# A logit table kept a partition at a time and loaded ahead of the soft experts, with a shorter way to the slots

**Profile.** The page is one execution under the profiler, slowest core; times in us unless marked ns, Lnnn a source line. Parts: engine busy times, 40 slices in busy tenths (PEclk is TensorE's granted clock), DMA queues, the critical chain, the costliest instruction groups (busy, mean ns, idle before and its releaser), DMA issues.

```text
span 423.7 us, 9451 instructions
## 1 busy us (share of the span) xinstructions
PE 363.5 (86%) x3885; PEld 315.5 (74%) x3885; DVE 233.2 (55%) x523; ACT 161.2 (38%) x331; POOL 116.1 (27%) x139
## 2 busy tenths in 40 slices
PE   5899999999999966899999999979799969019970
PEld 5788888888888856599999999969798924004450
DVE  6666677678686854575755657554646140041261
ACT  1344355345346530364544565434243110013250
POOL 2875446587297515000101101010101010000000
PEclk9999999999999995999999999989989967757986
DMA  7798999896364002899858655444435599930038
GB/s 142 166 249 226 276 236 230 180 239 131 67 146 97 30 22 74 243 292 380 301 171 323 228 175 158 149 152 150 152 121 172 166 375 384 354 107 2 2 138 310
DMA packets 115132, 79.61 MB, mean 188 GB/s; under 512 B 84638, under 2 KB 108463, under 8 KB 115088
## 3 DMA queue, kind: packets, MB, share of 16 engines
q1 hardware_dynamic: 106288, 72.62, 58.4%
q10 hardware_dynamic: 6752, 3.67, 3.2%
q0 software_dynamic: 2048, 2.70, 1.8%
HBM read 68.15 MB, written 13.51 MB: 193 GB/s over the span
## 4 chain that ended last, share of the span: by engine, by line
PE 77%; DVE 8%; DMA 7%; issue 3%; ACT 2%; DVEq 0%; POOL 0%; SPq 0%; POOLq 0%; ACTq 0%
PE bank L1565 16%; PE bank L1525 14%; PE bank L1348 6%; DMA bT_area<-slot_logits 6%; PE bank L1373 5%; PE bank L1379 5%; PE bank L1282 3%; PE bank L1368 3%; PE bank L1621 3%; PE bank L1273 2%; PE bank L1292 2%; PE bank L1313 2%; PE bank L1475 2%; PE bank L1600 2%; PE bank L1302 2%
## 5 line engine op out<-in xcount | busy, mean ns | idle before, releaser
L645 POOL DMA_INDIRECT slot_logits<-Lg,idu x16 | 15.3, 955 | 158.9 <-DVE Lg L1131 156.4
L1525 PE MATMUL bank<-xgTp_low,w1p_high 128*128 128x224 f32 x192 | 53.5, 279 | 1.6 <-DVE xgTp_low L1110 1.6
L1565 PE MATMUL bank<-hTp_high,w2p_low 128*128 128x224 f32 x192 | 54.7, 285 | 0.0
L1565 PE MATMUL bank<-hTp_low,w2p_high 128*128 128x224 f32 x192 | 54.0, 281 | 0.0
L1565 PE MATMUL bank<-hTp_high,w2p_high 128*128 128x224 f32 x192 | 53.9, 281 | 0.0
L1525 PE MATMUL bank<-xgTp_high,w1p_low 128*128 128x224 f32 x192 | 52.7, 274 | 0.0
L1525 PE MATMUL bank<-xgTp_high,w1p_high 128*128 128x224 f32 x192 | 52.6, 274 | 0.0
L1110 DVE TENSOR_TENSOR w2p_low<-w2s,w2p_high 128x1536 fp32r<-128x1536 f32 x16 | 28.1, 1754 | 36.7 <-ACT w2p_high L708 36.7
L1029 DVE TENSOR_TENSOR am<-bank,upper 128x512 f32<-128x512 f32 x48 | 30.9, 685 | 27.7 <-PE bank L1348 27.5
L1525 PEld LDWEIGHTS bank<-xgTp_low,w1p_high 128*128 128x128 f32 x192 | 36.9, 192 | 2.4 <-DVE xgTp_low L1110 1.8
L1565 PEld LDWEIGHTS bank<-hTp_high,w2p_low 128*128 128x128 f32 x192 | 38.4, 200 | 0.0
(11 more groups left out here) (225 smaller groups left out, 745.1 us busy)
## 6 DMA issues: line engine op xcount, KB each, us to landing
w1s<-in_moe_w_dram SPq DMA_DIRECT2D x8, 1536.0 KB, 6.6
w2s<-in_moe_w_dram SPq DMA_DIRECT2D x8, 1536.0 KB, 7.0
home<-in_moe_w_dram SPq DMA_DIRECT2D x6, 1536.0 KB, 13.1
rin<-in_r_dram SPq DMA_DIRECT2D x24, 192.0 KB, 3.7
kin<-in_k_dram SPq DMA_DIRECT2D x24, 192.0 KB, 4.8
vin<-in_v_dram SPq DMA_DIRECT2D x24, 192.0 KB, 3.8
out_dram<-home SPq DMA_DIRECT2D x12, 384.0 KB, 4.7
w1s<-in_moe_w_dram SPq DMA_DIRECT2D x6, 512.0 KB, 5.3
```

Source lines behind the costliest of these rows:

```text
L645: g.indirect_dma_start(out=l_d, out_offset=bass.IndirectOffsetOnAxis(ap=idu[e % 2][j][0:n, :], axis=0), in_=Lg[0:n, j, e, :], in_offset=No ...
L1525: last = T.matmul(bank[2 + f // 2][:, (f % 2) * T1:(f % 2 + 1) * T1], w1p[part_w][:, kk, f * P:(f + 1) * P], xgTp[part_x][:, kk, :], start ...
L1565: last = T.matmul(out_y, w2p[part_w][:, f, kk * P:(kk + 1) * P], hTp[part_h][:, f, :], start=(f == 0 and i == 0), stop=(f == NF - 1 and i ...
```

**Timings so far.**

| | before |
| --- | --- |
| median of 3 runs | 426.23 us |
| the profiled execution's own time | 425.4 us |
| its span | 423.7 us |
| PE busy | 363.5 us (86%) |
| DVE, ACT, POOL busy | 233.2, 161.2, 116.1 us |
| HBM over the span | 193 GB/s |
| chain that ended last | PE 77%, DVE 8%, DMA 7%, issue 3%, ACT 2% |
| granted PE clock, 350 to 360, 360 to 380, 380 to 403 us | 0.74, 0.64, 0.87 |
| DMA share in the same three stretches | 1.04, 0.78, 0.01 |

**Computes.**

```python
# x: 3072 rows (4 x 768) of 384 from the linear attention
do_compute = x @ w_skip > 0                      # rows that no expert takes stay as they are
e_idx = argmax(x[do_compute] @ w_gate)           # one of 8 experts a row, gate_w its probability
y[mask] = gate_w * (relu(xc[mask] @ w1[e]) @ w2[e])
x[do_compute] = xc + y

logits = x @ phi                                 # 3072 x 32: 8 experts of 4 slots
d = exp(logits - logits.max(0)); d /= d.sum(0) + 1e-9
slot_input = d.T @ x                             # 32 x 384
slot_out[4e:4e+4] = relu(slot_input[4e:4e+4] @ w1[e]) @ w2[e]
c = exp(logits - logits.max(1)); c /= c.sum(1) + 1e-9
out = c @ slot_out                               # 3072 x 384
```

**Patch.**

- The logit table in DRAM holds row `24 p + t` for partition p and tile t, instead of `128 t + p`. A partition's 24 logits of 32 lie in one piece of 3072 bytes, both when the table is stored and when it is read back. The indices of the indirect DMAs follow from the changed iota.
- ScalarE issues the table's load before its first soft expert, not after the first soft expert's ReLU. The softmax over slots on VectorE and ScalarE, and the turning of its tiles on TensorE, move one soft expert later.
- The slot sums are turned by the fold matrix in three matmuls (`ssb` as the weights), instead of being folded, divided and transposed. The division by the sum of `d` moves behind the soft experts' second matmul (`osb`).
- Logits, their exponentials and slot sums of experts 0 to 3 are no longer put after the sixth block of an expert's first matmul but after all eight; their PSUM place is the bank of the last third of y, and the waits on it come before that third.
- The last routed expert's first two thirds are turned back and added while its last third is multiplied; the last third has a bank of its own.
- The two runs of 8 warm-up matmuls before the first slot sums have 3 each, and SyncE no longer waits for that sum before it asks for the third expert's weights.

```diff
-    l_tiles = l_d.rearrange("(t p) s -> p t s", p=P)
+    l_tiles = l_d.rearrange("(p t) s -> p t s", t=NT)
...
-            iota("tok", 0, [[C, NT]], 1)
+            iota("tok", 0, [[1, NT]], NT)
...
             sp.dma_start(l_tiles, Lm).then_inc(ld_st, 16)
-            sp.wait_ge(S0_mm, 1)
...
+                if n == RAW:
+                    sp.wait_ge(S0_mm, 1)
                 if n - RAW < 3:
                     load_soft(sp, n - RAW)
...
             nc.scalar.activation(S0s[:, :], S0s[:, :], ACT.Copy, scale=mexp[:, 0:1]).then_inc(S0_scaled, 1)
 
+            for i in range(2):
+                act.wait_ge(l_scat[i], 32 * (E // 2))
+            act.dma_start(cc, l_tiles).then_inc(lt_in, 16)
...
                 nc.scalar.activation(hs[e % 2], bank[2 + e % 2][:, 0:F // 4], ACT.Relu).then_inc(hs_ready, 1)
-                if e == 0:
-                    for i in range(2):
-                        act.wait_ge(l_scat[i], 32 * (E // 2))
-                    act.dma_start(cc, l_tiles).then_inc(lt_in, 16)
-                if e == 1:
+                if e == 2:
                     act.wait_ge(csub_ready, 1)
                     nc.scalar.activation(cc, cc, ACT.Exp).then_inc(c_ready, 1)
...
-            dve.wait_ge(sfold_mm, 1)
-            link(V.tensor_scalar_add(den[:, :], bank[1][0:NSL, DM:DM + 1], EPS))
-            link(V.reciprocal(srec[:, :], den[:, :]))
-            V.tensor_scalar(sn, bank[1][0:NSL, 0:DM], srec[:, 0:1], None, ALU.mult).then_inc(sn_ready, 1)
             dve.wait_ge(slT_mm, 1)
-            V.tensor_copy(slT[:, :, :], bank[5][:, 0:KD * NSL].rearrange("p (k s) -> p k s", s=NSL)).then_inc(slT_ready, 1)
+            V.tensor_copy(slT[:, :, :], bank[1][:, 0:KD * NSL].rearrange("p (k s) -> p k s", s=NSL)).then_inc(slT_ready, 1)
...
                 if e == 0:
+                    dve.wait_ge(den_mm, 1)
+                    link(V.tensor_scalar_add(den[:, :], bank[0][:, 0:1], EPS))
+                    link(V.reciprocal(srec[:, :], den[:, :]))
+                if e == 1:
 
                     dve.wait_ge(lt_in, 16)
...
-            V.tensor_copy(osb, bank[7][:, 0:DM]).then_inc(osb_ready, 1)
+            V.tensor_scalar(osb, bank[7][:, 0:DM], srec[:, 0:1], None, ALU.mult).then_inc(osb_ready, 1)
...
-            warm_up(WARM, bank[5])
+            warm_up(WARM_SHORT, bank[5])
...
-                    if f == 5 and e in (MAX_AT, BACK_AT, SUM_AT):
-                        pe.wait_ge(y2_ready, 2 * e)
-                        if e == MAX_AT:
-                            logits_T(0)
...
+                if e == MAX_AT:
+                    logits_T(0)
+                elif e == BACK_AT:
+                    exp_T(0)
+                elif e == SUM_AT:
+                    slot_sum(0, bank[7]).then_inc(SA_mm, 1)
...
+                        if e == E - 1 and kk == KD - 1 and f == 4:
+
+                            pe.wait_ge(yc_ready, 2 * e + 1)
+                            pe.wait_ge(y2_ready, 2 * e)
+                            pe.wait_ge(h_lo, 4 * E)
+                            back_T((0, 1)).then_inc(y7_mm, 1)
+                            slot_L(e, (0, 1))
...
-            T.matmul(bank[1][0:NSL, 0:DM + 1], fold[:, 0:NSL], ssb[:, :], start=True, stop=True).then_inc(sfold_mm, 1)
-            pe.wait_ge(sn_ready, 1)
             for kk in range(KD):
-                last = T.transpose(bank[5][:, kk * NSL:(kk + 1) * NSL], sn[:, kk * P:(kk + 1) * P], ident[0:NSL, 0:NSL])
+                last = T.matmul(bank[1][:, kk * NSL:(kk + 1) * NSL], ssb[:, kk * P:(kk + 1) * P], fold[:, 0:NSL],
+                                start=True, stop=True)
             last.then_inc(slT_mm, 1)
+            T.matmul(bank[0][:, 0:1], fold[:, :], ssb[:, DM:DM + 1], start=True, stop=True).then_inc(den_mm, 1)
...
-                if e >= 2:
-                    quad_T(e - 2)
+                if e >= 3:
+                    quad_T(e - 3)
                 if e >= 1:
                     down(e - 1)
+            quad_T(G4 - 1)
             down(E - 1)
```

More of the change, by code:

```diff
@@ L67, in bass_linear_attention__top1_moe__soft_moe_kernel @@
     WARM = 8
-    WARM_ROWS = 32
+    WARM_SHORT = 3
     BLANK = 2
@@ L221, in bass_linear_attention__top1_moe__soft_moe_kernel @@
         ssb = sb("ssb", [P, DM + 1])
-        den = sb("den", [NSL, 1])
-        srec = sb("srec", [NSL, 1])
+        den = sb("den", [P, 1])
+        srec = sb("srec", [P, 1])
         slT = sb("slT", [P, KD, NSL])
@@ L229, in bass_linear_attention__top1_moe__soft_moe_kernel @@
         hm = [carve_low(NF, NSL) for _ in range(2)]
-        sn = carve_low(1, DM)[0:NSL, 0, :]
         osb = carve_low(1, DM)[:, 0, :]
@@ L340, in bass_linear_attention__top1_moe__soft_moe_kernel @@
         yb_mm = sem("yb_mm")
+        y7_mm = sem("y7_mm")
         l_mm = sem("l_mm")
@@ L366, in bass_linear_attention__top1_moe__soft_moe_kernel @@
         ssb_ready = sem("ssb_ready")
-        sfold_mm = sem("sfold_mm")
-        sn_ready = sem("sn_ready")
+        den_mm = sem("den_mm")
         slT_mm = sem("slT_mm")
@@ L459, in p_L, with p_third @@
             return of[0:(P, T1B)[j], DM:DM + NSL]
+        def p_third(j):
+            return bank[6][0:(P, T1B)[j], j * P:(j + 1) * P]
         def p_lgT(g):
-            return (bank[0], bank[4])[g][:, 0:T1]
+            return (bank[7][:, 2 * P:2 * P + T1], bank[4][:, 0:T1])[g]
         def p_dB(g, j):
-            return (bank[0], bank[5])[g][0:(P, T1B)[j], j * P:(j + 1) * P]
+            at = (2 + j, j)[g] * P
+            return (bank[7], bank[5])[g][0:(P, T1B)[j], at:at + P]
         def load_piece(eng, n, mat, i):
@@ L852, in quad_high, with copy_cT @@
                                      ACT.Copy).then_inc(c_hi, 1)
+            def copy_cT(g):
+                act.wait_ge(cT_mm, g + 1)
+                nc.scalar.activation(parts_c[:, 4 * g:4 * g + 4, :], bank[g % 2][:, :].rearrange("p (t q) -> p t q", q=P),
+                                     ACT.Copy).then_inc(cT_ready, 1)
             for e in range(E):
@@ L869, in _ @@
                         quad_high(g)
-                if e >= 2:
[L871 to L876, removed]
+                if e >= 3:
+                    copy_cT(e - 3)
+                    if e - 1 < G4:
+                        quad_high(e - 1)
+            copy_cT(G4 - 1)
             act.wait_ge(orep_mm, 1)
@@ L1132, in slot_logits, with add_cols @@
                                            ALU.mult, ALU.add).then_inc(lr_ready, 1)
+            def add_cols(e, j, lo, hi, y):
+                row = xg[0:(P, T1B)[j], e, j, :]
+                return V.scalar_tensor_tensor(row[:, lo:hi], y, row[:, GC:GC + 1], row[:, lo:hi], ALU.mult, ALU.add)
             def add_rows(e, j):
-                n = (P, T1B)[j]
-                row = xg[0:n, e, j, :]
                 dve.wait_ge(yb_mm, e + 1)
-                V.scalar_tensor_tensor(row[:, 0:DM], bank[j][0:n, 0:DM], row[:, GC:GC + 1], row[:, 0:DM],
-                                       ALU.mult, ALU.add).then_inc(y2_ready, 1)
+                add_cols(e, j, 0, DM, bank[j][0:(P, T1B)[j], 0:DM]).then_inc(y2_ready, 1)
             def row_max(g, name):
@@ L1187, in _ @@
                     w1_low(e + 1)
+            dve.wait_ge(y7_mm, 1)
+            for j in range(2):
+                add_cols(E - 1, j, 0, 2 * P, bank[j][0:(P, T1B)[j], 0:2 * P])
             slot_logits(E - 1)
@@ L1193, in _ @@
             V.tensor_tensor(M["0B"][:, :], M["0A"][:, :], M["B"][:, :], ALU.max).then_inc(m0_ready, 1)
-            add_rows(E - 1, 0)
-            add_rows(E - 1, 1)
+            dve.wait_ge(yb_mm, E)
+            for j in range(2):
+                add_cols(E - 1, j, 2 * P, DM, p_third(j)).then_inc(y2_ready, 1)
             dve.wait_ge(m_row, 1)
@@ L1239, in _ @@
                         quad_low(g)
-                if e >= 2 and e < G4:
-                    quad_low(e)
+                if e >= 3 and e - 1 < G4:
+                    quad_low(e - 1)
             dve.wait_ge(O_mm, E)
-            V.tensor_copy(osb, bank[7][:, 0:DM]).then_inc(osb_ready, 1)
+            V.tensor_scalar(osb, bank[7][:, 0:DM], srec[:, 0:1], None, ALU.mult).then_inc(osb_ready, 1)
             dve.wait_ge(s_hi, 1)
@@ L1462, in _, with back_T, slot_L @@
             last.then_inc(S0_mm, 1)
-            def y_back(e):
[L1466 to L1477, removed]
+            def back_T(kks, last_third=False):
+                for kk in kks:
+                    for j, n in ((0, P), (1, T1B)):
+                        to = p_third(j) if last_third else bank[j][0:n, kk * P:(kk + 1) * P]
+                        last = T.transpose(to, yTs[:, kk, j * P:j * P + n], ident[:, :])
+                return last
+            def slot_L(e, kks):
+                for kk in kks:
+                    for j, n in ((0, P), (1, T1B)):
+                        last = T.matmul(p_L(e, j), yTs[:, kk, j * P:j * P + n], wg[:, kk, NG:NG + NSL],
+                                        start=(kk == 0), stop=(kk == KD - 1))
+                return last
```

(21 more changed lines are left out.)

**Effect.** New time over old: 0.9179, so faster.

The changed kernel took 391.24 us (median of 4 runs, 389.02 to 391.75) against 425.79 us for the kernel before on the same chip (425.04 to 426.35): a ratio of 0.9179, with a 95% interval of 0.9139 to 0.9220. The forecast was 401.7 us, 396.5 to 408.0: the way was right, and the gain of 34.5 us was 10 us larger than the 24.5 us foretold. The profiled execution's span fell from 423.7 to 389.9 us.

What follows compares the result with a forecast made beforehand. The soft experts decide, where TensorE waits behind the logit table's read: gains of 19.9, 1.5, 2.4, 1.5 and 2 us make 27.3 us, less 2.8 us given back, for 401.7 us, range 396.5 to 408.0.

Steps and rivals of the forecast that it cites:

- the 19.9 us of idle time: Soft experts: TensorE's wait for the softmax over slots, behind the logit table's read; nearly the whole 19.9 us goes.
- three first matmuls: Soft experts: TensorE stands idle for 19.92 us after only three first matmuls.
- The mechanism: Logit table's read, 23.33 us: its 128-byte pieces take turns with the weights' far longer ones in the full queues.
- The read's start and length: Logit table's read: about 5 us with 3072-byte pieces, starting some 8 us earlier.
- the stalls in the routed experts, put at 2 us: Routed experts: the 0.76 us stall at the maximum and its like at two other experts go, 2 us.
- The work after the wait, put at 1.5 us: Soft experts: work after the wait begins at half clock; without the wait about 1.5 us more goes.
- The give-back of 2.8 us: Soft experts: 2.8 us given back, as VectorE's softmax holds up masks and the last weights land late.
- the last weights landing near 370 us: Soft experts: eight matrices at 375 to 400 GB/s want 32 to 34 us from about 337; TensorE can't run far ahead.
- The way from the slot sum to the first soft matmul: Slot sum's end to first soft matmul: loses one matmul, the division and a transpose, about 2.4 us.
- The tail of the last routed expert: End of the last routed expert: its tail should lose 1.5 us.
- The shorter warm-up: Warm-up matmuls: the prediction said only that the warm-ups come out even.

**Why the prediction was right in kind and 10 us short.**

**The main cause.** The soft experts fell from 53.16 to 31.28 us because the logit table is read in 3072-byte pieces: with the table laid out as before in the changed kernel, and all else kept, the read took 25.54 us again, TensorE stood idle for 16.49 us, and the kernel took 408.99 us, 17.75 us more. Loading ahead of the soft experts and moving the softmax one expert later is the smaller part: with that undone alone the kernel took 394.65 us, 3.4 us more (4.8 us more in the soft experts alone), and with both undone 414.89 us, 23.65 us more. The prediction had this: the 19.9 us of idle time would nearly all go. They did; 1.33 us of another wait, for the last soft expert's weights, stand in their place. (The prediction put the idle time after three first matmuls; the rows have 48, 24 and 24, four experts' worth. No term of its sum hangs on that.)

**The mechanism was right.** The prediction said that the table's 128-byte pieces take turns with the weights' longer ones. With the short pieces back and the weights held until the table was in, the read took 4.23 us (one run), against 25.54 us beside the weights; so short pieces are not slow by themselves. As many bytes in long pieces beside the weights took 7.3 us; so it is not the weights alone either. Turns one by one are not seen in a trace, but the sizes fit them, as an estimate: with 3072 / 16 = 192 pieces for each of the 16 DMA engines, between 338 and 365 us of the run with the short pieces the weights went as 4342 packets in 96.6% of 16 engines' 27 us, or 96 ns a packet, and the table's 3088 packets took 10.2%, or 14 ns each. 192 turns of 96 + 14 ns are 21 us of the 25.5 us; the other 4 us are open. The Trainium skill, in "DMA: Bandwidth & Descriptors", section "Queues, rings and completion order", says that each DMA engine goes round the queues that have work and changes at packets, typically of 9 to 17 descriptors. The runs agree with the turns, by the 4.23 and 25.54 us, but not with that size: the profile counts 3088 packets for the 3072 pieces here, and the 21 us rest on this count.

**The read's start and length were wrong, and cost nothing.** The read was to take about 5 us and start some 8 us earlier. It took 7.3 us. Measured from the first soft matmul it starts 2.9 us earlier (2.91 us after it before, with it now), because ScalarE first waits for the last scatters of the logits, which take 6.0 us to land. The later place of the softmax covered that: the maximum over slots follows VectorE's work without a wait.

**The failed step: the stalls in the routed experts, put at 2 us.** The small matmuls for logits, exponentials and slot sums of experts 0 to 3 stood in the midst of the first matmuls of experts 5, 6 and 7; the prediction counted one wait of 0.76 us there and its like at two other experts. The trace of the kernel before shows two more, 2.3 us for the exponentials (`dT`) and 1.8 us for their turned form (`dB`), at the turning of the next expert's rows in the bank that the small matmuls still held; and both were followed by 72 matmuls in 9.37 and 9.69 us where 8.06 us is usual (the granted clock was 0.71 from 284 to 289 us and 0.66 from 307 to 312 us). Experts 5 and 6 together lost 9.74 us by the change. With these matmuls put back alone, with their banks and waits, the kernel took 399.48 us, 8.24 us more (by its trace 8.95 us more in experts 5 to 7, and small shifts elsewhere). Against the 2 us foretold, this term explains 6 of the 10 us. Not all of its slow matmuls came back: in that kernel's trace only the first of the two waits had them behind it.

**The work after the wait, put at 1.5 us, was about 2.8 us.** After the idle time of the kernel before, one expert's second matmul took 2.79 us where 1.50 us is usual, a first one 2.21 us and not 1.48 us, four turnings 1.11 us and not 0.60 us, and two more 0.69 us and not 0.44 us: TensorE's granted clock had fallen (0.64 as the mean of 360 to 380 us, 0.55 from 380 to 386.6 us). Ahead of the wait, some 0.7 us went too, which was not foretold: the first 48 matmuls took 5.35 us before and 4.67 us after, at a granted clock of 0.50 (349.8 to 355 us) and 0.60 (338 to 343 us). Within 0.2 us the two make up the difference of the soft experts without their waits, 33.24 us (53.16 less 19.92) before and 29.95 us (31.28 less 1.33) after.

**The give-back of 2.8 us was 1.33 us.** The prediction gave 2.8 us of its gain back, for VectorE's masks of the hidden rows held up by the softmax, on which TensorE's timeline after shows no wait, and for the last weights landing near 370 us. That floor moved: the ninth and later weight matrices wait for the last routed expert, which now ends at 328.26 us and not 337.35 us, and the weights' traffic ends near 364 us and not near 374 us. A bound by a transfer must be moved with the event that starts the transfer.

**The small terms.** The way from the slot sum to the first soft matmul lost 1.57 us where 2.4 was foretold: three fold matmuls still take 1.49 us, at a granted clock of 0.50, and that for the denominator stands ahead of the soft experts with 0.38 us. The tail of the last routed expert lost 0.99 us (foretold 1.5), but that expert itself grew by 0.39 us: its wait of 0.8 us is gone, and turnings and logits of the tail, 1.15 us of TensorE, now stand in it. The shorter warm-up took 2.36 us off its stage, and the first expert's first 72 matmuls took 9.93 us and not 8.30 us, 1.63 us more. Of the five kernels run with a part undone, all with the same short warm-up, three took 8.30 us there and two 9.93 us, so the warm-up alone doesn't set it; it was not tested by itself. Of the 34.5 us, the parts undone on the chip hold 23.65 + 8.24 = 31.9 us, if they add; the remaining 2.7 us rest on the traces alone.

**What to carry to other kernels.**

Here a DMA of few bytes in thousands of short pieces was slow in the company of long ones (25.54 us) and not by itself (4.23 us): look at what else the DMA engines carry while such a table is read, and lay it out so that a partition reads one piece. Where a chain shows a wait of an engine, read on to the next instructions of that stage before the waits are counted: a second wait on the same bank, and matmuls at a lower clock behind it, here cost more than the first (2.3 and 1.3 us against 0.8 us in expert 5). When the end of a stretch is bounded by transfers, ask what starts them, and move the bound with it.

**What was not expected of the hardware.**

The store of the same table, earlier in the kernel, gained nothing from pieces 24 times as long: it landed in 11.7 us before and 12.0 us after, and over all runs in 11.7 to 12.6 us with short pieces and 10.8 to 13.1 us with long ones. It goes through the same queue as the large loads ahead of it, while the read has a queue of its own beside them; that this is the reason was not tried. And even the long pieces took 7.3 us beside the weights, more than the short ones took alone (4.23 us). From 338 to 346 us of the kernel after, a weight packet took 98 ns and one of the table's 113 ns of an engine, so 9 turns an engine are, as an estimate, 1.9 us; more than 5 us of the 7.3 us are open. The last scatters of the logits show a like difference with few packets: they landed 6.0 us after their issue beside the weights, and 2.1 us with the weights held.
